# Attention outputs from a float32 masked Gram matrix, with k and q in five parts

## The diff under test

The masked Gram matrix of q is kept as float32 (`wq`), its halves `ahi`, `alo` and the operations that made them go, and the outputs are one float32 product for each head. The tile `nat` holds, for each head, k high, k low, k high, q high, q low, each in 64 columns, so that one subtraction makes the low half of k and of q. The scale of the outputs is computed on ScalarE.

```diff
+    PART_AT = (0, 64, 192)
+    NAT = 320
...
+            wq[i] = sba(f"wq{i}", [P, H, P], F32)
...
-        nat = [sba(f"nat{i}", [P, 3, H, P], F16) for i in range(NCH)]
+        nat = [sba(f"nat{i}", [P, H, NAT], F16) for i in range(NCH)]
...
             def outputs(b, c):
...
+                wait(pe, w_ok, b, 4 * NCH, 4 * c + 4)
+                wait(pe, ub_ok, b, NCH, c + 1)
...
-                    mm(head(bank_y, h), ahi[i][:, 1, h, :], head(ub_hi, h), start=(c == 0 and h == 0), stop=False)
-                    mm(head(bank_y, h), ahi[i][:, 1, h, :], head(ub_lo, h), start=False, stop=False)
-                    x = mm(head(bank_y, h), alo[i][:, 1, h, :], head(ub_hi, h), start=False, stop=(h == H - 1))
+                    x = mm(head(bank_y, h), wq[i][:, h, :], head(ub_t, h), start=(c == 0 and h == 0), stop=(h == H - 1))
...
-                wait(dve, alo_ok, b, 4 * NCH, 4 * o + u - 1)
...
+                    wait(dve, y_mm, b, NCH, o - RING + 1)
+                    v.tensor_tensor(wq[o % RING][:, 4 * (u - 2):4 * (u - 1), :], ps, over_heads(upper, 4), ALU.mult)\
+                        .then_inc(w_ok, 1)
...
-            def y_scale(b, c):
-                wait(dve, y_ok, b, NCH, c)
-                v.tensor_tensor(fy[:, :], norms[c % NCH][:, H:H + 1], vmax[:, 2:3], ALU.mult)\
-                    .then_inc(fy_ok, 1)
...
+            def y_scale(b, c):
+                wait(act, y_ok, b, NCH, c)
+                wait(act, norm_ok, b, 3 * NCH, 3 * c + 2)
+                a_.activation(fy[:, :], norms[c % NCH][:, H:H + 1], ACT.Copy, scale=vmax[:, 2:3]).then_inc(fy_ok, 1)
...
-                if prep:
-                    a_hi(b, n, 2)
...
-                if prep:
-                    a_hi(b, n, 3)
...
-                for a in (0, 2):
-                    lo = g_.tensor_tensor(nat[i][:, a, :, 64:64 + D], knq[:, a // 2, :, :], nat[i][:, a, :, 0:D],
-                                          ALU.subtract)
-                lo.then_inc(nat_lo, 1)
-                g_.tensor_tensor(nat[i][:, 1, :, 0:D], knq[:, 0, :, :], nat[i][:, 0, :, 0:D], ALU.subtract)\
-                    .then_inc(nat_lo, 1)
+                parts = nat[o % NCH][:, :, :].rearrange("p h (five w) -> p h five w", five=5)
+                g_.tensor_tensor(parts[:, :, 1:5:3, 0:D], knq[:, :, :, :].rearrange("p a h d -> p h a d"),
+                                 parts[:, :, 0:4:3, 0:D], ALU.subtract).then_inc(nat_lo, 1)
...
             def times_beta(b, c):
...
+                wait(pool, y_mm, b, NCH, c)
...
-                if prep:
-                    a_lo(b, n, 2)
...
-                if prep:
-                    a_lo(b, n, 3)
```

More of the change, by code:

```diff
@@ L102, in delta_mix_mlp @@
         end_a("z_early")
-        ahi, alo, tri, trit, stk = ([None] * RING for _ in range(5))
+        ahi, alo, wq, tri, trit, stk = ([None] * RING for _ in range(6))
         i_last = (NCH - 1) % RING
         def inverse_buffers(i):
-            ahi[i] = sba(f"ahi{i}", [P, 2, H, P], F16)
-            alo[i] = sba(f"alo{i}", [P, 2, H, P], F16)
+            ahi[i] = sba(f"ahi{i}", [P, H, P], F16)
+            alo[i] = sba(f"alo{i}", [P, H, P], F16)
+            wq[i] = sba(f"wq{i}", [P, H, P], F32)
             trit[i] = sba(f"trit{i}", [P, H, P], F16)
@@ L132, in delta_mix_mlp @@
                 inverse_buffers(i)
-        nat = [sba(f"nat{i}", [P, 3, H, P], F16) for i in range(NCH)]
-        wfull = [sba(f"wfull{i}", [P, 4, P], F32) for i in range(2)]
+        nat = [sba(f"nat{i}", [P, H, NAT], F16) for i in range(NCH)]
+        wk = [sba(f"wk{i}", [P, 4, P], F32) for i in range(2)]
         ksq = sba("ksq", [P, H, D], F32)
@@ L587, in transposes @@
                     wait(pe, nat_hi, b, 2 * NCH, 2 * o + 2)
-                    wait(pe, nat_lo, b, 2 * NCH, 2 * o + 2)
+                    wait(pe, nat_lo, b, NCH, o + 1)
                     wait(pe, w_ok, b, 4 * NCH, 4 * o)
@@ L593, in transposes @@
                 for h in range(H):
-                    x = nc.tensor.transpose(tb[:, h * P:(h + 1) * P], nat[o % NCH][:, a, h, :], ident16[:, :])
+                    x = nc.tensor.transpose(tb[:, h * P:(h + 1) * P], nat[o % NCH][:, h, PART_AT[a]:PART_AT[a] + P], ident16[:, :])
                 x.then_inc(tr_mm, 1)
@@ L600, in transpose_q @@
                 for h in range(H):
-                    x = nc.tensor.transpose(tb[:, h * P:(h + 1) * P], nat[o % NCH][:, 2, h, :], ident16[:, :])
+                    x = nc.tensor.transpose(tb[:, h * P:(h + 1) * P], nat[o % NCH][:, h, PART_AT[2]:PART_AT[2] + P], ident16[:, :])
                 x.then_inc(tr_mm, 1)
@@ L640, in level_z @@
                     wait(pe, t1_sb, b, NCH, o + 1)
-                    wait(pe, ahi_ok, b, 4 * NCH, 4 * o + 2)
+                    wait(pe, ahi_ok, b, 2 * NCH, 2 * o + 2)
                 else:
@@ L646, in level_z @@
                 for h in range(H):
-                    x = mm(dst[:, h], ahi[i][:, 0, h, :], src[:, h], start=(h == 0), stop=(h == H - 1))
+                    x = mm(dst[:, h], ahi[i][:, h, :], src[:, h], start=(h == 0), stop=(h == H - 1))
                 x.then_inc(z_mm, 1)
@@ L706, in residual @@
                 wait(pe, u1_ok, b, NCH, c + 1)
-                wait(pe, alo_ok, b, 4 * NCH, 4 * c + 2)
+                wait(pe, alo_ok, b, 2 * NCH, 2 * c + 2)
                 mm(bank_r[0][:, 0:HD], ident4096[:, :], u1_16[:, :], start=True, stop=False)
                 for h in range(H):
-                    mm(head(bank_r[0], h), ahi[i][:, 0, h, :], head(u1_16, h), start=False, stop=False)
-                    x = mm(head(bank_r[0], h), alo[i][:, 0, h, :], head(u1_16, h), start=False, stop=(h == H - 1))
+                    mm(head(bank_r[0], h), ahi[i][:, h, :], head(u1_16, h), start=False, stop=False)
+                    x = mm(head(bank_r[0], h), alo[i][:, h, :], head(u1_16, h), start=False, stop=(h == H - 1))
                 x.then_inc(res_mm, 1)
@@ L728, in new_state @@
                         for a in range(2):
-                            x = mm(head(bank_r[0], h), nat[c % NCH][:, a, h, :], head(u, h),
+                            x = mm(head(bank_r[0], h), nat[c % NCH][:, h, PART_AT[a]:PART_AT[a] + P], head(u, h),
                                    start=(h + k + a == 0), stop=(h == H - 1 and k + a == 2))
@@ L734, in outputs @@
                 i = c % RING
-                wait(pe, ahi_ok, b, 4 * NCH, 4 * c + 4)
-                wait(pe, alo_ok, b, 4 * NCH, 4 * c + 4)
+                wait(pe, w_ok, b, 4 * NCH, 4 * c + 4)
+                wait(pe, ub_ok, b, NCH, c + 1)
                 if c == 0:
                     wait(pe, y_ok, b, NCH, c)
-                if c == NCH - 1:
-                    wait(pe, ubhi_ok, b, NCH, c + 1)
-                    wait(pe, ublo_ok, b, NCH, c + 1)
                 for h in range(H):
-                    mm(head(bank_y, h), ahi[i][:, 1, h, :], head(ub_hi, h), start=(c == 0 and h == 0), stop=False)
-                    mm(head(bank_y, h), ahi[i][:, 1, h, :], head(ub_lo, h), start=False, stop=False)
-                    x = mm(head(bank_y, h), alo[i][:, 1, h, :], head(ub_hi, h), start=False, stop=(h == H - 1))
+                    x = mm(head(bank_y, h), wq[i][:, h, :], head(ub_t, h), start=(c == 0 and h == 0), stop=(h == H - 1))
                 x.then_inc(y_mm, 1)
@@ L1047, in masked @@
                     wait(dve, bmask_ok, b, NCH, o + 1)
-                wait(dve, alo_ok, b, 4 * NCH, 4 * o + u - 1)
-                m = beta_mask[:, 4 * u:4 * u + 4, :] if u < 2 else over_heads(upper, 4)
                 ps = bank_tr[(u + 1) % 2][:, :].rearrange("p (h t) -> p h t", h=4)
-                v.tensor_tensor(wfull[u % 2][:, :, :], ps, m, ALU.mult).then_inc(w_ok, 1)
+                if u < 2:
+                    wait(dve, alo_ok, b, 2 * NCH, 2 * o + u - 1)
+                    v.tensor_tensor(wk[u][:, :, :], ps, beta_mask[:, 4 * u:4 * u + 4, :], ALU.mult).then_inc(w_ok, 1)
+                else:
+                    wait(dve, y_mm, b, NCH, o - RING + 1)
+                    v.tensor_tensor(wq[o % RING][:, 4 * (u - 2):4 * (u - 1), :], ps, over_heads(upper, 4), ALU.mult)\
+                        .then_inc(w_ok, 1)
             def tt1(b, o):
                 i = o % RING
-                wait(dve, ahi_ok, b, 4 * NCH, 4 * o + 2)
-                v.tensor_tensor(trit[i][:, :, :], ahi[i][:, 0, :, :], over_heads(tt1_mask16[:, :], H), ALU.mult)\
+                wait(dve, ahi_ok, b, 2 * NCH, 2 * o + 2)
+                v.tensor_tensor(trit[i][:, :, :], ahi[i][:, :, :], over_heads(tt1_mask16[:, :], H), ALU.mult)\
                     .then_inc(tt1_ok, 1)
@@ L1103, in state_sum @@
                     v.tensor_tensor(state[:, :], bank_r[0][:, 0:HD], state[:, :], ALU.add).then_inc(s_ok, 1)
-            def y_scale(b, c):
-                wait(dve, y_ok, b, NCH, c)
-                v.tensor_tensor(fy[:, :], norms[c % NCH][:, H:H + 1], vmax[:, 2:3], ALU.mult)\
-                    .then_inc(fy_ok, 1)
             def zero_pads(x):
```

(36 more changed lines are left out.)

## The program it belongs to

```python
k_n = k / (np.linalg.norm(k, axis=-1, keepdims=True) + 1e-06)
for t in range(S):                      # B, H, S, D = 4, 8, 768, 48
    y[:, :, t] = np.einsum('bhd,bhde->bhe', q[:, :, t], state)
    v_old = np.einsum('bhde,bhd->bhe', state, kt)
    state = state + bt[:, :, :, None] * np.einsum('bhd,bhe->bhde', kt, vt - v_old)
...
theta = x @ w_theta                     # x is y, (B, S, H * D)
y = w_tok_r @ (x * np.cos(theta)) + w_tok_i @ (x * np.sin(theta))
u = x + y
x2 = u + np.maximum(u @ w_ch, 0.0)
...
return x2 + np.maximum(normalised(x2) @ w_ch1, 0.0) @ w_ch2
```

## The kernel as it stood

| what | value |
|---|---|
| median of three runs | 1053.11 us |
| profiled execution | 1051.96 us, its span 1050.1 us |
| busy over the span | TensorE 86%, VectorE 62%, ScalarE 49%, GpSimd 52% |
| busy from 60 to 320 us (attention) | TensorE 208.2, VectorE 220.1, ScalarE 206.2, GpSimd 225.9 of 260 us |
| one step there (L1073 on VectorE starts at 212.10 and again at 228.95) | 16.85 us |
| `a_lo` on GpSimd, L1767 | 96 times, mean 1163 ns |
| `natural_lo` on GpSimd, L1745 and L1748, in the step from 212.10 us | 2.48 us for two, 0.91 us for one |
| transposes of float32, 128 columns, L839 | 72 times, mean 284 ns |

### Its profile

How to read it: one execution, slowest core, us unless ns; L and a number is a source line. 1 busy time by engine, 2 the same in 40 slices (tenths; PEclk the granted TensorE clock), 3 DMA queues, 4 the chain that set the end, 5 groups by cost and what they waited for, 6 DMA issues and landing times.

```text
span 1050.1 us, 27624 instructions
## 1 busy us (share of the span) xinstructions
PE 899.1 (86%) x10771; PEld 836.3 (80%) x10771; DVE 652.6 (62%) x1013; ACT 515.9 (49%) x889; POOL 546.8 (52%) x484
## 2 busy tenths in 40 slices
PE   2688878787878787768979899798999999999998
PEld 1577767676767676658979889798899999999998
DVE  6788889788978897779581753815433333333331
ACT  3578888688868887656341331404422322322320
POOL 4679898789878989455452422513222222222210
PEclk9789999899999999989999999999999999999999
DMA  8011211121212113023101020025010110110100
GB/s 293 2 41 33 63 41 56 35 63 34 62 35 63 38 58 115 9 87 111 46 35 57 7 82 0 30 83 176 34 39 16 37 39 15 34 41 15 35 19 23
DMA packets 36908, 55.13 MB, mean 52 GB/s; under 512 B 6464, under 2 KB 33344, under 8 KB 36800
## 3 DMA queue, kind: packets, MB, share of 16 engines
q1 hardware_dynamic: 36800, 53.59, 15.9%
HBM read 39.42 MB, written 14.16 MB: 51 GB/s over the span
## 4 chain that ended last, share of the span: by engine, by line
PE 37%; POOL 22%; issue 21%; DVE 15%; ACT 3%; POOLq 1%; DVEq 0%; DMA 0%; SPq 0%; ACTq 0%
PE bank L829 11%; PE bank L830 11%; PE bank L831 11%; POOL alo L1767 6%; POOL nat L1745 3%; POOL beta_mask L1729 3%; DVE r L1242 3%; POOL nat L1748 2%; POOL vs_t L1754 2%; DVE turns L1238 2%; POOL ksq L1724 1%; POOL ub_t L1774 1%; DVE z L1250 1%; DVE r L1240 1%; DVE turns L1236 1%
## 5 line engine op out<-in xcount | busy, mean ns | idle before, releaser
L1679 ACT ACTIVATE h_hi<-bank 128x384 fp32r<-128x384 f32 x96 | 47.3, 492 | 148.8 <-PE bank L831 148.7
L1067 DVE TENSOR_TENSOR zt<-bank,const 128x512 f16<-128x512 f32 x144 | 98.8, 686 | 30.9 <-PE bank L647 29.6
L1767 POOL TENSOR_TENSOR alo<-wfull,ahi 128x512 f16<-128x512 f32 x96 | 111.4, 1163 | 4.3 <-ACT ahi L1419 4.3
L1368 DVE SCALAR_TENSOR_TENSOR h_lo<-bank,h_hi 128x384 fp32r<-128x384 f32 x96 | 53.2, 557 | 93.6 <-ACT h_hi L1679 93.6
L829 PE MATMUL bank<-xn_hi,w_hi 128*128 128x384 f32 x288 | 96.3, 335 | 4.0 <-issue 2.6
L829 PE MATMUL bank<-wtok,z 128*128 128x384 f32 x288 | 97.5, 338 | 2.5 <-DVE z L1250 1.5
L831 PE MATMUL bank<-wtok,z 128*128 128x384 f32 x288 | 96.7, 336 | 0.0
L830 PE MATMUL bank<-wtok,z 128*128 128x384 f32 x288 | 96.6, 336 | 0.0
L831 PE MATMUL bank<-h_hi,w_lo 128*128 128x384 f32 x288 | 96.3, 334 | 0.0
L829 PE MATMUL bank<-h_hi,w_hi 128*128 128x384 f32 x288 | 96.3, 334 | 0.0
L830 PE MATMUL bank<-h_lo,w_hi 128*128 128x384 f32 x288 | 96.3, 334 | 0.0
(11 more groups left out here) (173 smaller groups left out, 2847.8 us busy)
## 6 DMA issues: line engine op xcount, KB each, us to landing
kq<-k_tokens SPq DMA_DIRECT2D x24, 192.0 KB, 2.5
kq<-q_tokens SPq DMA_DIRECT2D x24, 192.0 KB, 2.6
vall<-v_tokens SPq DMA_DIRECT2D x4, 1152.0 KB, 12.0
vraw<-v_tokens SPq DMA_DIRECT2D x24, 192.0 KB, 2.8
x_attention<-y_t SPq DMA_DIRECT2D x24, 192.0 KB, 1.9
xn<-x_attention SPq DMA_DIRECT2D x4, 1152.0 KB, 5.9
x_second<-ut SPq DMA_DIRECT2D x24, 192.0 KB, 1.9
x<-x_second SPq DMA_DIRECT2D x8, 576.0 KB, 4.1
```

Of the source, the lines that this page charges most:

```text
L1067: v.tensor_tensor(first_half(zt[lv], lv), compact(bank_z, lv), mask, ALU.mult).then_inc(z_sb, 1)
L1368: v.scalar_tensor_tensor(h_lo[:, f, :], banks[2 + f % 3][:, 0:TB], 0.0, h_hi[:, f, :].bitcast(F32), ALU.max, ALU.subtract).then_inc(hlo_ok, 1)
L1679: a_.activation(h_hi[:, f, :], banks[2 + f % 3][:, 0:TB], ACT.Relu).then_inc(hhi_ok, 1)
L1767: g_.tensor_tensor(alo[o % RING][part], wfull[u % 2][:, :, :], ahi[o % RING][part], ALU.subtract)\
```

## A guess before measuring

The prediction took the loop through the state, not nearly back-to-back GpSimd, to bound each 16.85 us step. About 0.2 us from the state's low half and 0.26 us for v, times 23, made 11 us: 1041 us, between 1020 and 1056.

## Measured

Run time went up by 4.3%.

The changed kernel takes 1098.63 us (median of four runs, 1089.75 to 1101.81) against 1052.37 us before: a ratio of 1.043 with a 95% interval of 1.036 to 1.049, so about 46 us slower. The profiled execution took 1101.18 us, its span 1099.0 us. Its first page holds the surprise: GpSimd's busy time fell from 547 to 464 us, yet TensorE's rose by 67 us, and the row of granted clocks is full of sevens and eights in the attention stage.

A forecast was written before the change was run, and what follows sets the result against it.

The forecast's parts named there:

- the 4 us per step that it saves: GpSimd, attention step: two 1.16 us subtractions go, three of 3.4 us become one of 1.8; little lies on the path.
- the waits for the low half of the state and for the scaled v: Attention step: TensorE waits 0.70 us for the state's low half; the scaled v is waited for 0.26 us.
- the extra 0.8 us of the output products: TensorE, before the last level: eight float32 products take about 1.4 us where 24 half-precision ones start within 0.58 us.
- TensorE's wait of 0.70 us for the low half of the state: TensorE, attention step: existing wait of 0.70 us, mostly used up by the longer output products.
- 0.2 us of the 0.5 us: State's low half on GpSimd: starts 0.5 us sooner without a removed subtraction; perhaps 0.2 us remains after the longer products.
- Its sum for a slower outcome: Output products on TensorE: at 0.3 us or more each, steps grow about 0.8 us, near 1071 us; slower: chance 0.18.
- 0.26 us for the scaled v: Attention step: the 0.26 us wait for the scaled v goes, because GpSimd arrives early.
- 1.4 us per step, 0.8 more than the float16 ones: TensorE output products: eight float32 ones take about 1.4 us, estimated from the 128-column transposes.
- a saving of 1.6 us on GpSimd: GpSimd: three subtractions for k and q, 3.4 us together, become one estimated at 1.8 us.
- the sum that left 0.5 us gained per step: Attention step: perhaps 0.2 us from the state's low half with 0.26 us for v, about 0.5 us gained.

## Looking back

### Why the prediction was wrong

**The main cause.** The kernel became slower because TensorE's granted clock fell from 2.4 to 1.2 GHz in most attention steps (18 of 22 had a mean clock below the full one, against 3 before), just where a step ends. This took both halves of the change: one long GpSimd subtraction made TensorE pause 1.8 us, and 1.8 us of float32 products followed. With the pause filled by 28 products of the identity whose results are not used, and nothing taken away, the time fell from 1098.6 to 1066.1 us, the mean clock from 60 to 420 us rose from 0.88 to 0.99, and again only 3 steps were below the full clock. Each beside its own measurement of the kernel before (1052.4 and 1050.2 us), the loss went from 46 to 16 us: some 30 us were the clock. The other 16 us are for the most part the longer path at the full clock, 17.45 instead of 16.86 us per step; 0.59 us in 23 steps are 13.6 us.

**Right: what goes.** The prediction said that GpSimd, though nearly back to back, would give little of the 4 us per step that it saves, and that the waits for the low half of the state and for the scaled v would go. They went, and GpSimd then waits nearly 3 us for the state. With the float32 outputs and the scale on ScalarE but the three subtractions kept, a step at the full clock takes 16.71 instead of 16.86 us: with GpSimd relieved and the products paid for, only 0.15 us per step is left. The whole kernel, at 1050.8 us, shows no difference from before; 9 of its 22 steps ran below the full clock.

**Wrong, the sum itself.** The prediction let the extra 0.8 us of the output products use up TensorE's wait of 0.70 us for the low half of the state, and yet kept 0.2 us of the 0.5 us by which that same low half comes earlier. Its sum for a slower outcome was another: the longer products less the 0.70 us and less 0.26 us for the scaled v. Put into that, 0.8 us more leaves a gain of 0.16 instead of 0.5 us per step, and about 1049 us. That the 0.15 us above agree with this is luck, since the products took 1.2 and not 0.8 us more.

**Wrong, a size: the float32 products.** They were put at 1.4 us per step, 0.8 more than the float16 ones, from float32 transposes of 128 columns and without the working. They take 1.8 us, 16 records at about 0.11 us, so 1.2 more. The Trainium skill, "FP8 and Floating Point Precision", section "TensorE Precision Notes", gives true float32 four passes through the array. The trace shows two records for each product and no passes, so it neither bears this out nor contradicts it; an estimate from four times the 25 ns at which the float16 products follow each other would be 0.8 us, and the measured 1.8 us decides.

**Wrong, a term left out: the collision.** The single subtraction was counted as a saving of 1.6 us on GpSimd. It runs for 2.1 us beside VectorE's addition of the identity to the first inverse, which grows from 1.29 to 2.01 us and lies on the path; before, the addition ran beside two shorter subtractions in a row. In both kernels it ended 0.55 us after the subtraction that was running when it started, so one long subtraction holds it longer than the first of two short ones. At the full clock this adds 0.74 us to a step: 17.45 us against 16.71 us with the three subtractions kept. With the subtraction moved behind the state's low half, the addition takes 0.69 us and the subtraction 1.63 us, so each lengthened the other. The Trainium skill, "SBUF — State Buffer", section "Who interferes with whom", says that a VectorE instruction with two inputs in SBUF contends with a GpSimd instruction that reads SBUF. The addition has two such inputs, and the trace agrees. The five parts and the scale on ScalarE, with the float16 outputs kept, cost 1.1%, a kernel of 1062.7 us.

**The step that failed.** The step that failed is the sum that left 0.5 us gained per step, each term at one clock and each for itself. It put the collision at nothing, 0.72 us on VectorE's addition, and the float32 products 0.4 us too low, so a step at the full clock grew by 0.59 us. And it put the clock at nothing, which cost 30 of the 46 us; its way to the slower side, 1071 us, was again only a longer product. Neither half of the change costs much alone, 1.1% and 0.2%; together they cost 4.3%, because the clock fell where the two met. With the pause of 1.9 us and float16 outputs, the clock stayed at 0.97; with float32 outputs and a pause of 1.1 us, at 0.96; with 1.8 us of float16 products behind the long pause, at 0.97 and 1073.5 us. With the float32 products moved into the pause, the time was 1052.8 us, as before the change.

**What stays open.** Why float32 products behind a pause lower the clock where as long a run of float16 products hardly does was not settled. The kernel with the long float16 run also left the halves of q's masked Gram matrix to GpSimd and ScalarE, so it is not the changed kernel in all but the products. Nor is it a matter of one length of pause: behind a pause of 1.1 us the float32 products still went with a lower clock in 9 of 22 steps, where the kernel before had 3.

### What to carry to other kernels

When an engine's work is merged into fewer, longer instructions, look at what runs beside them on the engine that sets the pace: the saving may come back there. Work for TensorE that can stand in one of its pauses should be tried there (here 1052.8 instead of 1098.6 us); behind the pause it costs its length and perhaps the clock of what follows. Cost two halves of a change together wherever they meet on one engine: here their sum was a third of what both did.

### What the runs showed of the hardware that was not expected

Extra TensorE work can save time: 28 products of the identity per step, 1.7 us, took 32.5 us off. The clock told two kinds of product apart: behind the same pause, 1.8 us of float32 products left a mean of 0.88 from 60 to 420 us and 18 of 22 steps below the full clock, 1.8 us of float16 products 0.97 and 7 of 22.

A start 0.02 us earlier or later decides whether a tiny VectorE operation takes 0.14 or 1.16 us. The scale of the outputs, one column, did so in the kernel before, ahead of a GpSimd subtraction in one step and behind it in the next:

```profile
86.26 0.14 DVE L1107 TENSOR_TENSOR fy<-norms,vmax 128x1 f32<-128x1 f32 x1
86.28 1.16 POOL L1767 TENSOR_TENSOR alo<-wfull,ahi 128x512 f16<-128x512 f32 x1
...
103.38 1.16 POOL L1767 TENSOR_TENSOR alo<-wfull,ahi 128x512 f16<-128x512 f32 x1
103.40 1.16 DVE L1107 TENSOR_TENSOR fy<-norms,vmax 128x1 f32<-128x1 f32 x1
```

It took 0.14 to 0.15 us in 6 of its 24 steps and about 1.15 us in the others; on ScalarE it takes 0.28 us in all of them.
